# A gated layer's first products by Strassen's seven-product scheme, inside the program of the expert layer

**Profile.** One profiled execution on the slowest core, in us unless ns is written; L12 is line 12 of the kernel. 1 busy time (PEld: TensorE's weight loads), 2 busy tenths in 40 slices (PEclk: granted clock), 3 DMA queues, 4 the chain that ended last, 5 costly groups with the idle time before them and its releaser, 6 DMA issues. The chain is left out here.

```text
span 1627.0 us, 37684 instructions
## 1 busy us (share of the span) xinstructions
PE 1567.5 (96%) x15674; PEld 1397.5 (86%) x15674; DVE 824.5 (51%) x1473; ACT 524.3 (32%) x1008; POOL 346.4 (21%) x503
## 2 busy tenths in 40 slices
PE   4898999999989999999999999999899999999999
PEld 3787888888888889999999999999788888888887
DVE  5777888888634345555555555555542222222222
ACT  3344444444321332334332343223342222222222
POOL 4664554555314720013200140000000000000000
PEclk9899999999999999999999999999999999999999
DMA  5344444452367553123132142120120000000000
GB/s 129 74 92 131 107 120 94 105 133 73 85 199 285 188 188 116 34 84 131 64 117 75 42 137 82 65 78 1 58 88 20 1 20 1 20 0 19 0 20 20
DMA packets 184255, 134.06 MB, mean 82 GB/s; under 512 B 84736, under 2 KB 153728, under 8 KB 184096
## 3 DMA queue, kind: packets, MB, share of 16 engines
q1 hardware_dynamic: 184096, 131.78, 27.4%
HBM read 106.59 MB, written 25.17 MB: 81 GB/s over the span
## 5 line engine op out<-in xcount | busy, mean ns | idle before, releaser
L1438 DVE SCALAR_TENSOR_TENSOR acc<-bank,pn,acc 128x384 f32<-128x384 f32 x312 | 189.0, 611 | 90.6 <-PE bank L1523 90.6
L1522 PE MATMUL bank<-w2sh,hpool 128*128 128x384 f32 x576 | 194.6, 338 | 0.0
L1523 PE MATMUL bank<-w2sh,hpool 128*128 128x384 f32 x576 | 193.7, 336 | 0.0
L1521 PE MATMUL bank<-w2sl,hpool 128*128 128x384 f32 x576 | 192.4, 334 | 0.0
L1479 DVE SCALAR_TENSOR_TENSOR hpool<-bank,hpool 128x512 fp32r<-128x512 f32 x144 | 99.5, 692 | 147.7 <-ACT hpool L1387 147.7
L1387 ACT ACTIVATE hpool<-bank 128x512 fp32r<-128x512 f32 x144 | 86.0, 599 | 235.7 <-PE bank L1523 235.7
L1789 DVE TENSOR_TENSOR prod<-bank,gate 128x512 f32<-128x512 f32 x72 | 49.7, 690 | 207.8 <-ACT gate L1736 207.8
L1522 PEld LDWEIGHTS bank<-w2sh,hpool 128*128 128x128 f32 x576 | 108.0, 187 | 11.6
L1521 PEld LDWEIGHTS bank<-w2sl,hpool 128*128 128x128 f32 x576 | 108.2, 188 | 10.9
L1335 ACT ACTIVATE bank<-bank 128x512 f32<-128x512 f32 x108 | 62.9, 582 | 150.3 <-PE bank L1523 150.3
L1736 ACT ACTIVATE gate<-bank 128x512 f32<-128x512 f32 x72 | 43.0, 598 | 207.1 <-PE bank L1825 207.1
(11 more groups left out here) (227 smaller groups left out, 3777.5 us busy)
## 6 DMA issues: line engine op xcount, KB each, us to landing
brep<-in_beta SPq DMA_DIRECT2D x24, 256.0 KB, 5.6
xpool<-x_hi SPq DMA_DIRECT2D x22, 256.0 KB, 3.1
xpool<-x_lo SPq DMA_DIRECT2D x22, 256.0 KB, 4.0
k_raw<-in_k SPq DMA_DIRECT2D x12, 384.0 KB, 4.2
v_raw<-in_v SPq DMA_DIRECT2D x12, 384.0 KB, 6.0
q<-in_q SPq DMA_DIRECT2D x12, 384.0 KB, 6.3
x_hi<-yhi SPq DMA_DIRECT2D x48, 96.0 KB, 2.1
x_lo<-ylo SPq DMA_DIRECT2D x48, 96.0 KB, 2.2
```

The lines of the kernel that those rows point to most:

```text
L1438: return nc.vector.scalar_tensor_tensor(out=rows, in0=src[:, 0:D], scalar=pn[:, tile, e:e + 1], in1=rows, op0=ALU.mult, op1=ALU.add)
L1521: mm(dst, stat[0], mov[1], start=first, stop=False, skip_group_check=True)
L1522: mm(dst, stat[1], mov[0], start=False, stop=False, skip_group_check=True)
L1523: return mm(dst, stat[0], mov[0], start=False, stop=last, skip_group_check=True)
```

**Timings so far.**

- median of 3 runs: 1632.22 us (1628.08 to 1632.43)
- profiled execution, its own time: 1628.91 us
- its span: 1627.0 us
- TensorE busy: 1567.5 us, 96%
- DVE busy: 824.5 us, 51%
- ACT busy: 524.3 us, 32%
- GpSimd busy: 346.4 us, 21%
- moved by DMA: 134.06 MB

**Computes.**

```python
# attention: q, k, v (4, 8, 768, 48), a delta rule over time; its output is x (3072, 384)
for t in range(S):
    y[:, :, t] = einsum('bhd,bhde->bhe', q[:, :, t], state)
    v_old = einsum('bhde,bhd->bhe', state, k_n[:, :, t])
    state = state + beta_t * einsum('bhd,bhe->bhde', k_n[:, :, t], v_t - v_old)

# experts: w1 (4, 384, 1024), w2 (4, 1024, 384)
for e in range(4):
    out += p[:, e:e + 1] * (np.maximum(x @ w1[e], 0.0) @ w2[e])

# gated layer: w_gate, w_val (384, 1536), w_out (1536, 384)
gate = 1.0 / (1.0 + np.exp(-(x @ w_gate)))
return gate * (x @ w_val) @ w_out
```

**Modification.** The separate program of the gated layer is gone. Its work follows the experts' groups in the same blocks of code as 36 units: for each of 3 sets of 1024 tokens and each of 6 groups of 256 hidden columns, one unit for the gate and one for the value, each by the same 11 products as an expert's group. A gate unit ends in four sigmoids, a value unit in four products with them, and each of those is copied to a high part by ACT and gets its low part from DVE. The eight output pieces of the group before are spread over both units. The output is summed in `acc` and stored from there.
The finished tokens are turned during the last expert's groups (and, for the last two sets, early gated units), six turns for each set; blocks and sums of blocks go to DRAM and are loaded back as the experts' blocks are. GpSimd makes the sums of the gated weights three units ahead.
In the attention, at the first window, DVE makes two of the four blocks of a masked tile that GpSimd made, the second product goes to other banks, and TensorE runs 28 filler matmuls whose result nobody reads. In the last window the low part of the output is stored and reloaded on ACT's queue.

```diff
-                        for b in range(NB):
+                        for b in range(2 if w == 0 and which == 1 else 0, NB):
                             mask = level_mask[quarter(b), 0:BLK].unsqueeze(1).to_broadcast([BLK, HH, BLK])
...
+                    if step == "y" and w == NW - 1 and o == 1:
+                        for n in range(2):
+                            act.wait_ge(yl_done, 2 * w + n + 1)
+                            for c in range(2):
+                                tok = first_token(w, c)
+                                rows = x_lo.rearrange("(j two d) n -> two d j n", two=2, d=D)[n]
+                                act.dma_start(rows[:, :, tok:tok + P],
+                                              ylo[n][DP * c:DP * c + D, :, :].bitcast(F32)).then_inc(y_out[n], 16)
...
+                        if w == 0 and which == 0:
+                            dve.wait_ge(ah_done, 2)
+                            for b in range(2):
+                                share = level_mask[quarter(b), 0:BLK].unsqueeze(1).to_broadcast([BLK, HH, BLK])
+                                nc.vector.tensor_tensor(XY[1][quarter(b), :, 0, :], Ah[p][quarter(b), half(1), quarter(b)],
+                                                        share, ALU.mult).then_inc(x1_share, 1)
...
+                            src = free[par] if w == 0 and which == 1 else bank[par]
+                            nc.vector.tensor_tensor(A32[p][:, every(which, par), :], wide(src), mask,
                                                     ALU.mult).then_inc(ap_done, 1)
...
+                def busy(n):
+
+                    for _ in range(n):
+                        mm(bank[6][:, 0:P], ident[:, :], ident[:, :], start=True, stop=True)
+
+                busy(10)
...
+                        if w == 0 and which == 1:
+                            busy(4)
...
-                        else:
+                        elif w:
                             pe.wait_ge(ap_done, 4 * w + 2)
-                        product(which, 0).then_inc(ap_rdy, 1)
+                        product(which, 0, free if w == 0 and which == 1 else bank).then_inc(ap_rdy, 1)
+                        if w == 0 and which == 1:
+                            busy(14)
...
-def experts(nc, bank, x_hi, x_lo, xc, w1, w2, early, acc, w1raw, w2raw, w1_in, room, x_first, x_first_in, half, ahead):
+def layers(nc, bank, x_hi, x_lo, xc, yc, w1, w2, w_gate, w_val, w_out, out, early, acc, ident, id_in, w1raw, w2raw,
+           stage, w1_in, room, x_first, x_first_in, half):
...
+    NQ = w_gate.shape[1] // (2 * P)
+    NU, NALL = NG + 2 * NS * NQ, NG + NS * NQ
...
+        p5, prod, t0, t1 = (tb[:, i, :] for i in range(4))
...
+        total_parts = [stage[:, 2 * T:3 * T], room[:, 6 * T:7 * T]]
...
+        y_stored = sem("y_stored")
+
+        FIRST_TURN = {0: range(29, 35), 1: (35, 36, 38, 40, 42, 44), 2: range(46, 58, 2)}
+        TURN = {u: (s, i) for s, at in FIRST_TURN.items() for i, u in enumerate(at)}
+        TURNED = ((0, 1), (0, 0), (1, 1), (1, 0), (2, 0), (2, 1))
+        BLOCK = (None, B11, B22, B21, B31, B32)
...
+        def loaded(at):
+            return max(last_unit((at - NSLOT) // 9), made(at))
+
...
+                def store_made(u):
+                    s, i = TURN[u]
+                    if BLOCK[i] is not None:
+                        sp.wait_ge(q_done, NUMBER["turn", u] + 1)
+                        for part in range(2):
+                            sp.dma_start(yc[part][s, :, BLOCK[i], :].bitcast(F32), direct_parts[part].bitcast(F32))\
+                                .then_inc(direct_out, 16)
+                    for n in TOTAL.get(i, ()):
+                        sp.wait_ge(t2_split, 2 * (4 * s + SPLIT[n]))
+                        for part in range(2):
+                            sp.dma_start(yc[part][s, :, n, :].bitcast(F32), total_parts[part].bitcast(F32))\
+                                .then_inc(total_out, 16)
...
+                def split_total(s, n):
+                    m = 4 * s + SPLIT[n]
+                    pool.wait_ge(t2_done, m)
+                    past(pool, total_out, 32 * (m - 1))
+                    src = t0 if n == T3 else t1
+                    nc.gpsimd.tensor_copy(total_parts[0], src).then_inc(t2_split, 1)
+                    pool.wait_ge(t2_split, 2 * m - 1)
+                    nc.gpsimd.tensor_tensor(total_parts[1], src, total_parts[0].bitcast(F32),
+                                            ALU.subtract).then_inc(t2_split, 1)
+
...
+                def released(u, n):
+
+                    if u < 0:
+                        act.wait_ge(hl_done, KH * (NCK - 1) + (2, 1, 3, 4)[n])
+                    elif kind_of(u) is None:
+                        act.wait_ge(ql_done, 4 * u + n + 1)
+                    elif kind_of(u) == 0:
+                        act.wait_ge(sig_done, 4 * ((u - NG) // 2) + n + 1)
+                    else:
+                        act.wait_ge(prod_done, 4 * ((u - NG) // 2) + n + 1)
...
+                def renew_gated(v):
+                    k = NJ * (E - 1) + v
+                    raw, j = (raw_gate, raw_val)[v % 2], v % NJ
+                    act.wait_ge(sums_done, 4 * k + 4)
+                    for src, at in (*direct(raw, 0), (sums[:, :, :], slice(S1, S4 + 1))):
+                        last = copy(wc[0][:, j, at, :], src)
+                    last.then_inc(w1_hi, 1)
...
+                            act.wait_ge(ready, u + 1)
+                            taken(n)
+                            nc.scalar.activation(gates[:, g % 2, n, 1, :], src[:, :],
+                                                 ACT.Sigmoid).then_inc(sig_done, 1)
                         else:
-                            act.wait_ge(hl_done, KH * (NCK - 1) + n + (n == 1))
-
-                    act.wait_ge(p1_rdy, g + 1)
-                    old(1)
+                            act.wait_ge(prod_done, 4 * (g - NG) + n + 1)
+                            copy(h[:, n, 0, :], prod).then_inc(qh_done, 1)
...
+                        renew_out(g - NG)
+                    if u in TURN and BLOCK[TURN[u][1]] is not None:
+                        s, i = TURN[u]
+                        n = 5 * s + STORED[BLOCK[i]]
+                        act.wait_ge(q_rdy, NUMBER["turn", u] + 1)
+                        past(act, direct_out, 32 * (n - 1))
+                        copy(direct_parts[0], obank[NUMBER["turn", u] % 3][:, :]).then_inc(turned, 1)
...
+                def turn(u):
+                    if u not in TURN:
+                        return
+                    s, i = TURN[u]
+                    n = NUMBER["turn", u]
+                    src = obank[n % 3][:, :]
+                    dve.wait_ge(q_rdy, n + 1)
+                    if i == 0:
+                        past(dve, t2_split, 8 * s)
+                        if s == 0:
+                            dve.wait_ge(xb_done, 4 * NS)
+                        nc.vector.tensor_copy(t0, src).then_inc(q_done, 1)
+                        return
+                    dve.wait_ge(turned, 5 * s + STORED[BLOCK[i]])
+                    if i == 1:
+                        nc.vector.tensor_tensor(t1, t0, src, ALU.subtract).then_inc(t2_done, 1)
+                    if i == 2:
+                        nc.vector.tensor_tensor(t0, src, t0, ALU.subtract).then_inc(t2_done, 1)
+                        dve.wait_ge(t2_split, 8 * s + 2)
+                        nc.vector.tensor_tensor(t1, src, t1, ALU.subtract).then_inc(t2_done, 1)
+                    if i == 3:
+                        dve.wait_ge(t2_split, 8 * s + 6)
+                        nc.vector.tensor_tensor(t1, src, t1, ALU.subtract).then_inc(t2_done, 1)
+                    past(dve, direct_out, 32 * (5 * s + STORED[BLOCK[i]] - 1))
+                    nc.vector.tensor_tensor(direct_parts[1], src, direct_parts[0].bitcast(F32),
+                                            ALU.subtract).then_inc(q_done, 1)
...
+                    def product(n, src, ready):
+                        dve.wait_ge(ready, u + 1)
+                        dve.wait_ge(sig_done, 4 * (g - NG) + n + 1)
+                        past(dve, ql_done, 4 * g + n)
+                        nc.vector.tensor_tensor(prod, src[:, :], gates[:, g % 2, n, 1, :],
+                                                ALU.mult).then_inc(prod_done, 1)
+
...
+                        total(g - 1, 4)
+                        add_a()
+                        product(0, BB, c11_rdy)
+                        total(g - 1, 5)
...
+                        add_d()
+                        product(1, BA, c12_rdy)
+                        total(g - 1, 6)
+                        low(1, BA)
+                        product(2, BC, c21_rdy)
+                        low(2, BC)
+                        product(3, BD, c22_rdy)
+                        total(g - 1, 7)
+                        low(3, BD)
 
...
+                def turn(u):
+                    if u not in TURN:
+                        return
```

(131 more changed lines are left out.)

511 lines of the change are left out of this document (258 added, 253 removed).

**Forecast.** The prediction took TensorE to bound the changed stretch, busy for all 300 us between 1300 and 1600 us. Its sum was 1632 - 25 - 6 - 2 - 3 + 5 = 1601 us, range 1586 to 1620.

**Effect.** The kernel needs nearly the same time, 0.48% less.

The changed kernel takes 1621.58 us (median of 6 runs, 1619.07 to 1625.25); the kernel before took 1629.64 us in its 6 runs, the three measured beside the change among them. The ratio is 0.9952, with a 95% interval of 0.9933 to 0.9971: faster by 8 us, where 31 us were forecast, and just outside the range. The profiled execution has a span of 1619.9 us (1627.0 before).

What follows compares the result with a forecast made beforehand.

Steps and rivals of the forecast that it cites:

- The saved products: Gated layer: 1188 product matmuls instead of 1296; the 108 saved, at 0.23 us each, give 25 us.
- The stops between units: Gated units: the product chain through one buffer delays the next unit's seed, stalling 0.3 us at 18 boundaries, 5 us.
- the way to the other side: Gated units: longer chain or late stored blocks stall 1 us or more in each of 36, about 1635 us; slower 0.06.
- The seam between the experts and the gated layer: Before the gated layer: turning hidden in the last expert removes TensorE's 4.4 us wait and 1.8 us of low clock, about 6 us.
- The end: End of the kernel: one wait less, 2 us.
- The start: Attention start: 0.81 clock over 22 us costs 4 us; filler matmuls and shared masks give back 2 to 4, counted 3.

**Why the forecast of 31 us became 8.**

The forecast was faster by 31 us, 1601 us; measured were 8 us. It was right that TensorE bounds the gated layer and that 11 products for 12 shorten its work. The step that failed is the only term on the other side, the stalls that the new form adds: it was put at 5 us, and they took about 22. The main cause is that two orders of work, one in GpSimd's queue and one in ACT's, stood in TensorE's way in the new program. With GpSimd's second split moved behind the weight sums and ACT's seed copy moved ahead of the last high copy, the rest as in the changed kernel, the stretch from the second expert group to the end fell from 1032.2 to 1010.3 us and the ratio to the kernel before from 0.995 to 0.976. Term by term:

- The saved products, forecast 25 us. They gave 21. Four tiles of the kernel before took 4 times 6.23 = 24.9 us; a pair of units (one for the gate, one for the value), the same work, takes 23.75 us once nothing stops it, 1.17 us less, 18 times. The term took 0.23 us for each of 108 matmuls, but the steps of the new form are a little longer, about 0.231 us where the value half of the old form had 0.227, and that counts on all the matmuls that stay.
- The stops between units, forecast 5 us (0.3 us at 18 boundaries). They cost 9.5: a pair took 24.43 us with the stop and 23.75 without, at 14 boundaries. The chain was the one that the forecast laid out (product, high copy, low part, next product through one buffer, then ACT's seed, the copy from which the next unit's second bank starts), but it took 0.69 us for every low part. Beside GpSimd's weight work the third low part takes 1.16 us. With that work and the ACT copies ahead of it moved later the low part took 0.69 us and the pair 23.95 us: 0.48 of the 0.68 us are this contention, 0.2 the chain itself. What the forecast missed is that the preparation of the weights had gone to GpSimd, whose busy time rose from 346 to 574 us, and that it would run at the same time as a DVE operation on SBUF alone.
- Stops for stored blocks, not in the sum; the forecast had late blocks only as the way to the other side. Two of them cost about 12 us, 7.1 between matmuls and 5 in slow matmuls behind, and not because loads came late: GpSimd waited for its own store, 4.06 us from issue to landing, before it could use the one sum buffer again, and the weights of the next unit, which had nothing to do with that store, queued up behind. With the second split later in GpSimd's order, both became short stops of 0.68 us, and 10.5 us went. The slow matmuls behind each long stop come at steps of 0.43 us for 0.23, at a granted clock of 0.50.
- The seam between the experts and the gated layer, forecast 6 us. It gave 7.4: stops between matmuls of 1.15 and 4.6 us and 1.6 us of slow steps went, and the new program has nothing in their place. This term held.
- The end, forecast 2 us. It gave about 0.5 us: the last low part still stops TensorE, for 0.42 us where it was 0.69, and from the last matmul's start to the end it is 3.2 us for 3.5.
- The start, forecast 3 us. All edits of the attention together gave nothing: with the attention of the kernel before in the new program the ratio was 0.995, as with the new attention. The traces show a gain and a loss. The start does give its 3 us: near 36 us ACT stands at the same copy about 3 us earlier in all six traces with the new attention. The forecast expected it from a higher clock, and the traces show none: at 24 to 41 us the granted clock was 0.73 to 0.92 in these six traces and full in the two with the old attention, and at 60 to 82 us it was 0.81 in both kernels of the comparison. The shared masks and other banks remain as the source, which no run took apart from the filler matmuls. At the end of the attention the same stretch of work takes 3 to 5 us longer with the new attention (18.5 to 19.7 us for 14.7 and 15.5). Four DMA issues on ACT (2.68 us) stand there ahead of a copy and stop TensorE for 1.9 us; the rest of the loss was not taken apart.

With the terms as measured, -21 + 9.5 + 12 - 7.4 - 0.5 is -7.4 us, and the stretch from the second expert group to the end fell by 7.4.

How little of the scheme's own gain was left is seen with one product put back into each gated unit, the 108 matmuls again: the pair grew by 0.70 us, not by the 1.38 us of its six matmuls, all 14 short stops between units vanished, and the ratio was 0.999. Half of what the shorter units save on TensorE was lost to the short stops alone, in which TensorE waits for the chain on DVE and ACT; with the two long stops the whole of it was (9.5 and 12 us against 21). What the change kept in this form is mostly the closed seam.

The Trainium skill has a rule for the contention, in "SBUF — State Buffer", section "SBUF: two separate sides": DVE and GpSimd share a pair of ports as an exclusive lock for the length of an instruction, which a DVE operation with two inputs in SBUF needs against a GpSimd operation that reads SBUF. The traces agree: the low part reads two SBUF tiles and took up to 1.16 us for 0.69 when a GpSimd subtraction of two SBUF tiles was under way, and the product, which reads one input from PSUM, kept its 0.69 us beside the same work.

**What to carry to other kernels.**

When work is taken off the bounding engine, lay out the chain of the other engines anew for the shorter period, with the durations that hold beside what now runs next to it: a DVE operation on two SBUF tiles was 0.69 us alone and up to 1.16 us beside GpSimd. In each engine's queue, put what the bounding engine needs next (a seed, the sums of weights) ahead of what only follows a slow event, such as the landing of a store into a single buffer. When a large edit gives less than its matmul count says, compare the period of one steady unit first, then look at the few units that are longer than it: here the first showed 9.5 us of loss and the second 12. And when a part of an edit measures as nothing, look at the same operations along the two traces, since it can be a gain of 3 us and a loss of as much.

**What the runs showed of the hardware.**

- A DVE subtraction of two SBUF tiles of 128x512 took up to 1.16 us beside GpSimd's subtractions of SBUF tiles and 0.69 us when those were moved; products and sums with one operand in PSUM stayed at 0.69 and 0.70 us.
- After a stop of 2.9 or 4.2 us of TensorE in an otherwise full stretch, 512-column matmuls came every 0.43 us, for 0.23, over the next 3 and 6 us, at a granted clock of 0.50 (1.2 GHz); after the stops of 0.58 us one step of 0.33 us was longer.
- With filler matmuls and shared masks near the start the granted clock was 0.73 to 0.92 at 24 to 41 us in all six traces, and 1.00 in the two traces without them. At 60 to 82 us it was 0.81 to 0.92 with them, and 0.81 and 1.00 without.
